# Softmax row factors through DRAM instead of through selection matmuls, and another order of POOL's splits

**Profile.** One profiled execution on the slowest core, in us unless ns is written; L12 is line 12 of the kernel. 1 busy time (PEld: TensorE's weight loads), 2 busy tenths in 40 slices (PEclk: granted clock), 3 DMA queues, 4 the chain that ended last, 5 costly groups with the idle time before them and its releaser, 6 DMA issues.

```text
span 1048.0 us, 17035 instructions
## 1 busy us (share of the span) xinstructions
PE 937.5 (89%) x5372; PEld 782.4 (75%) x5372; DVE 518.2 (49%) x1362; ACT 478.7 (46%) x1206; POOL 167.1 (16%) x157
## 2 busy tenths in 40 slices
PE   7899898989967899999999999999879779779785
PEld 4777676767755688888888888889877768768674
DVE  4777777777755743321131131122356664756662
ACT  3777777777754433211111011111336565556572
POOL 4434435253412000000000000000112020020000
PEclk8999999999997999999999999999988989889898
DMA  8545454444300133300000000000000001011111
GB/s 197 137 101 122 113 124 113 106 114 100 87 12 21 52 110 101 81 1 0 1 1 1 1 1 1 1 1 1 1 24 23 24 24 46 23 33 35 46 46 45
DMA packets 90532, 54.10 MB, mean 52 GB/s; under 512 B 67280, under 2 KB 75472, under 8 KB 90480
## 3 DMA queue, kind: packets, MB, share of 16 engines
q1 hardware_dynamic: 89280, 53.13, 19.7%
q10 hardware_dynamic: 1200, 0.30, 0.1%
HBM read 34.46 MB, written 4.79 MB: 37 GB/s over the span
## 4 chain that ended last, share of the span: by engine, by line
PE 72%; DVE 8%; issue 7%; POOL 6%; ACT 2%; DMA 2%; SPq 1%; POOLq 0%; DVEq 0%; ACTq 0%
PE slot L773 9%; PE slot L774 9%; PE slot L775 9%; PE ptp L773 6%; PE ptp L774 6%; PE ptp L775 6%; PE ptp L817 6%; PE O L843 5%; PE slot L797 4%; POOL cut L638 3%; PE slot L798 3%; PE slot L908 2%; DMA KX<-QK 2%; PE slot L872 2%; POOL cut L636 1%
## 5 line engine op out<-in xcount | busy, mean ns | idle before, releaser
L1118 ACT ACTIVATE Pb<-biased,row_min 64x576 f32<-64x576 f32 (+4 forms) x240 | 144.9, 604 | 132.0 <-DVE row_min L1392 129.7
L1278 ACT ACTIVATE hhi<-ptp 128x512 fp32r<-128x512 f32 (+1 forms) x80 | 44.4, 555 | 324.4 <-PE ptp L775 324.4
L1592 DVE SCALAR_TENSOR_TENSOR hlo<-ptp,hhi 128x512 fp32r<-128x512 f32 (+1 forms) x80 | 51.0, 638 | 282.6 <-ACT hhi L1278 282.6
L817 PE MATMUL ptp<-identf,Pb 128*128 128x128 f32 (+1 forms) x720 | 117.0, 272 | 30.3 <-issue 29.0
L797 PE MATMUL slot<-QK 128*128 128x288 f32 (+4 forms) x288 | 105.6, 371 | 24.2 <-DMA KX<-QK 19.1
L1403 DVE TENSOR_TENSOR PTlo<-ptp,PThi 128x320 fp32r<-128x320 f32 (+4 forms) x240 | 116.6, 487 | 16.4 <-ACT PThi L1131 11.5
L1392 DVE CUSTOM_DVE_ANT_0 biased<-slot,ncum 64x576 f32<-64x576 f32 (+4 forms) x160 | 86.6, 541 | 70.8 <-PE slot L801 60.5
L773 PE MATMUL slot<-hhi,w2hi 128*128 128x512 f32 (+1 forms) x320 | 117.8, 368 | 0.3 <-DVE hlo L1592 0.3
L775 PE MATMUL ptp<-uhi,w1lo 128*128 128x512 f32 (+1 forms) x320 | 117.7, 368 | 0.0
L773 PE MATMUL ptp<-uhi,w1hi 128*128 128x512 f32 (+1 forms) x320 | 117.7, 368 | 0.0
L775 PE MATMUL slot<-hhi,w2lo 128*128 128x512 f32 (+1 forms) x320 | 117.7, 368 | 0.0
(11 more groups left out here) (165 smaller groups left out, 1855.8 us busy)
## 6 DMA issues: line engine op xcount, KB each, us to landing
KX<-QK SPq DMA_DIRECT2D x48, 288.0 KB, 3.9
ncum<-neg_cum SPq DMA_DIRECT2D x32, 288.0 KB, 4.6
qkn<-in_q SPq DMA_DIRECT2D x32, 128.0 KB, 2.9
vn<-in_v SPq DMA_DIRECT2D x32, 128.0 KB, 3.7
w1raw<-in_moe_w_ch SPq DMA_DIRECT2D x16, 256.0 KB, 2.8
w2raw<-in_moe_w_ch SPq DMA_DIRECT2D x16, 256.0 KB, 3.1
out<-osb SPq DMA_DIRECT2D x16, 256.0 KB, 2.0
qkn<-in_k SPq DMA_DIRECT2D x30, 128.0 KB, 2.5
```

The source lines that it names most:

```text
L817: last = pe.transpose(ptp[n % 2][:, j * w:(j + 1) * w], Pb[i][0:w, j * P:(j + 1) * P], identf[0:w, 0:w])
L1118: act.activation(Pb[i][0:w, 0:n], biased[0:w, m % 2, 0:n], ACT.Exp, bias=row_min[0:w, m % 10:m % 10 + 1], scale=-1.0, accum_out=row_sum[u] ...
L1592: dve.scalar_tensor_tensor(out=hlo[f % 2][:, 0:n], in0=hidden_bank(c, f), scalar=0.0, in1=hhi[f % 2][:, 0:n], op0=ALU.max, op1=ALU.subtrac ...
```

**Old kernel.**

| what | value |
| --- | --- |
| measured time, median of 3 | 1050.15 us (1050.11 to 1052.22) |
| the profiled execution: its own time | 1050.81 us |
| its span | 1048.0 us |
| phase A, about | 0 to 314 us |
| mixer and feed-forward, about | 314 to 754 us |
| phase C, about | 754 to 1048 us |
| busy TensorE / VectorE / ScalarE / POOL | 937.5 / 518.2 / 478.7 / 167.1 us |
| chain that ended last: PE / issue / POOL / DMA | 72% / 7% / 6% / 2% |
| TensorE's waits for POOL's low part of q and k, 60 to 320 us | 10.6 us in 11 waits, the longest 1.1 us |
| six selection matmuls in phase A | about 0.8 us per pair |

**Reference program.**

```python
cum = np.cumsum(np.maximum(s, 0.0), axis=-1)
bias = -(cum[:, :, :, None] - cum[:, :, None, :])
scores = np.where(causal, -1e9, scale * q @ k.T + np.minimum(bias, 0.0))
attn = np.exp(scores - scores.max(-1, keepdims=True))
attn = attn / (attn.sum(-1, keepdims=True) + 1e-09)
x = attn @ v                                   # 4 batches, 8 heads
...                                            # mixer and feed-forward: x = u + relu(u @ w1) @ w2
for e in range(4):                             # experts, width 64
    a = np.exp(scores_e - scores_e.max(-1, keepdims=True)); a[causal] = 0
    a /= a.sum(-1, keepdims=True) + 1e-09
    out += gate[..., e:e+1] * (a @ (x @ wv[e])) @ wo[e]
```

**Patch.** Four things change together. POOL splits q and k before it splits V. The six selection matmuls, their two-bank PSUM unit and the selection matrix are gone; the ring is laid out without the unit. VectorE copies the transposed factors, ten rows of 128 floats (512 bytes), unsplit from PSUM to `invT`; before, ScalarE copied 64 rows and VectorE subtracted. SyncE's queue stores them to DRAM and, once they have landed, loads each head's row back into 64 partitions of `norm`. The store stands behind the exchange of K, the load behind the first `ncum` load (phase A) or at the first score tile of the second head (phase C).

```diff
             def values_a(d, kind):
                 for u in range(2):
                     pair = at(u, 2, d)
-                    if kind == "first" and u == 0:
+                    if kind != "last" or u == 0:
                         cut_pair(kind, u, d)
                     pool.wait_ge(v_in[u], at(48, 48, d))
                     dst = split_v(pool, phA, u, pair, vn[u][:, :, :, :], kind == "first")
                     pool.wait_ge(v_part, at(u + 1, 2, d))
                     pool.tensor_tensor(dst[1], vn[u][:, :, :, :], dst[0], ALU.subtract).then_inc(phA.v_split, 1)
-                    if kind == "first" and u == 0:
-                        select_rows(0)
-                    elif kind != "last" or u == 0:
-                        cut_pair(kind, u, d)
                     if exists(d, u - 2):
-                        part, less = (kind, 0) if u else ("middle", 1)
-                        scale_rows(at(u - 2, 2, d), u, units(phA, part, ("RB", u))[0], less, d)
+                        scale_rows(at(u - 2, 2, d), u)
...
+            def store_factors(ph, u, pair):
+
+                sp.wait_ge(ph.inv_rows, at(1, 1, pair))
+                hold(sp)
+                sp.dma_start(factors_dram[u].rearrange("h (t p) -> (h t) p", p=P), invT[:, :]).then_inc(ph.inv_stored, 16)
+
+            def load_norm(ph, u, pair, first=False):
+
+                sp.wait_ge(ph.inv_stored, at(16, 16, pair))
+                if not first:
+                    sp.wait_ge(ph.scaled, at(0, 1, pair))
+                hold(sp)
+                for h in range(2):
+                    sp.dma_start(norm[h * D:(h + 1) * D, :], factors_dram[u, h:h + 1, 0:S].to_broadcast([D, S])).then_inc(ph.norm_in, 16)
...
                     if more or u == 0:
                         exchange_k(phA, 1 - u, kind, d)
+                    if exists(d, u - 1):
+                        store_factors(phA, 1 - u, at(u - 1, 2, d))
+                    if more or u == 0:
                         load_ncum(at(u + 1, 2, d), 0, when_read(kind, ("S", u, 0, NT - 1), d))
+                    if exists(d, u - 1):
+                        load_norm(phA, 1 - u, at(u - 1, 2, d), kind == "first")
                     if more:
                         load_v(at(u + 2, 2, d), u)
...
+                    elif x[0] == "S" and x[2:] == (0, LAG + 1) and exists(d, x[1] - 1):
+                        store_factors(phC, 1 - x[1], at(x[1] - 1, 2, d))
+                    elif x[0] == "S" and x[2:] == (1, 0) and exists(d, x[1] - 1):
+                        load_norm(phC, 1 - x[1], at(x[1] - 1, 2, d), kind == "first")
...
-            for lo in [0, P, 2 * P, HALF, 3 * P, 4 * P]:
-                j = lo // P
-                hi = min((j + 1) * P, HALF if lo < HALF else S)
-                last = pe.matmul(slot_of(c)[:, lo // HALF, lo % HALF:lo % HALF + hi - lo], sel[:, j, :],
-                                 invT[:, lo - j * P:hi - j * P], start=lo % HALF == 0, stop=hi in (HALF, S))
-            last.then_inc(ph.filled, c.banks)
...
-            act.activation(invT[:, :], factor_rows[0:64, :], ACT.Copy).then_inc(ph.invT_hi, 1)
...
-            act.activation(two(norm[:, :]), slot_view(c), ACT.Copy).then_inc(ph.freed[c.bank], 1)
...
-        def dve_factor_rows(dve, ph, count):
-            dve.wait_ge(ph.invT_hi, count)
-            dve.tensor_tensor(invT[32:64, :], factor_rows[32:64, :], invT[32:64, :], ALU.subtract)\
-               .then_inc(ph.invT_lo, 1)
-
-        def dve_scale(dve, ph, d, pair, norm_at):
+        def dve_factor_rows(dve, ph, d, u, done, count):
+
+            dve.wait_ge(done, count)
+            if exists(d, u - 2):
+
+                dve.wait_ge(ph.inv_stored, at(16 * (u - 1), 32, d))
+            dve.tensor_copy(invT[:, :], factor_rows[0:2 * NT, :]).then_inc(ph.inv_rows, 1)
+
+        def dve_scale(dve, ph, d, pair):
 
             dve.wait_ge(ph.o_done, at(2 * pair + 2, 4, d))
-            wait_slot_read(dve, ph, *norm_at)
+            dve.wait_ge(ph.norm_in, at(32 * (pair + 1), 64, d))
             dve.tensor_tensor(y[:, :], summed[pair % 2][:, :], norm[:, :], ALU.mult).then_inc(ph.scaled, 1)
```

More of the change, by code:

```diff
@@ L98, in attention_moe_experts_kernel @@
     neg_cum_dram: bass.AP,
+    factors_dram: bass.AP,
     out: bass.AP,
@@ L160, in attention_moe_experts_kernel @@
     inv = sb("inv", [P, P], F32)
-    invT = sb("invT", [64, P], F32R)
-    sel = sb("sel", [64, NT, P], F32R)
+    invT = sb("invT", [2 * NT, P], F32)
     norm = sb("norm", [P, S], F32)
@@ L277, in attention_moe_experts_kernel @@
         burst_set = sem("burst_set")
-        consts, held, sel_made = sem("consts"), sem("held"), sem("sel_made")
+        consts, held = sem("consts"), sem("held")
         s_in, cum_step, cum_stored = sem("s_in"), sem("cum_step"), sem("cum_stored")
@@ L305, in attention_sems @@
             ph.inverted = sem(f"inverted{tag}")
-            ph.invT_hi = sem(f"invT_hi{tag}")
-            ph.invT_lo = sem(f"invT_lo{tag}")
+            ph.inv_rows = sem(f"inv_rows{tag}")
+            ph.inv_stored = sem(f"inv_stored{tag}")
+            ph.norm_in = sem(f"norm_in{tag}")
             ph.o_low = sem(f"o_low{tag}")
@@ L336, in size @@
                 return 1 if ORDER[x[3]] < NT - 1 else 2
-            return 2 if x[0] == "RB" or x in (("V", 0), ("OUT", 0)) else 1
+            return 2 if x in (("V", 0), ("OUT", 0)) else 1
         SEQ_A = []
@@ L345, in attention_moe_experts_kernel @@
             a, b, n = score[2 * u], score[2 * u + 1], natural(1 - u)
-            SEQ_A += [a[0], n[0], a[1], n[1], a[2], n[2], a[3], n[3], a[4], ("RB", 1 - u)]
+            SEQ_A += [a[0], n[0], a[1], n[1], a[2], n[2], a[3], n[3], a[4]]
             SEQ_A += [b[0], n[4], b[1], n[5], b[2], b[3], b[4]]
@@ L350, in attention_moe_experts_kernel @@
         phA.plan, phA.per, phA.per_bank = lay_ring(
-            SEQ_A, size, natural(0), lambda x: x != ("RB", 1),
-            lambda x: x[0:2] != ("N", 0), [("RB", 1)], BODIES_A)
+            SEQ_A, size, natural(0), lambda x: True, lambda x: x[0:2] != ("N", 0), [], BODIES_A)
         a, b, c, d_ = score
@@ L358, in attention_moe_experts_kernel @@
         Q, K = ([[(what, u, half) for half in range(2)] for u in range(2)] for what in "QK")
-        SEQ_C = [a[0], K[1][0], a[1], K[1][1], a[2], Q[1][0], a[3], Q[1][1], a[4], ("RB", 1)] + b
-        SEQ_C += [V[0], c[0], OUT[0], V[1], c[1], V[2], c[2], OUT[1], c[3], OUT[2], c[4], ("RB", 0)]
+        SEQ_C = [a[0], K[1][0], a[1], K[1][1], a[2], Q[1][0], a[3], Q[1][1], a[4]] + b
+        SEQ_C += [V[0], c[0], OUT[0], V[1], c[1], V[2], c[2], OUT[1], c[3], OUT[2], c[4]]
         SEQ_C += [d_[0], V[3], OUT[3], d_[1], OUT[4], V[4], d_[2]] + K[0] + [d_[3]] + Q[0] + [d_[4]]
@@ L364, in attention_moe_experts_kernel @@
         phC.plan, phC.per, phC.per_bank = lay_ring(
-            SEQ_C, size, V + K[0] + Q[0], lambda x: x != ("RB", 1) and x[0] != "OUT",
-            lambda x: x[0] != "V" and not (x[0] in "QK" and x[1] == 0), [("RB", 1)] + OUT, B)
+            SEQ_C, size, V + K[0] + Q[0], lambda x: x[0] != "OUT",
+            lambda x: x[0] != "V" and not (x[0] in "QK" and x[1] == 0), OUT, B)
         gate_step, gate_in, gate_exped = sem("gate_step"), sem("gate_in"), sem("gate_exped")
@@ L573, in _ @@
             bodies(sp, phA, feed)
+            store_factors(phA, 1, 2 * BODIES_A - 1)
+            load_norm(phA, 1, 2 * BODIES_A - 1)
             for f in range(2, FT):
@@ L600, in body_c @@
                         exchange_k(phC, x[1], kind, d)
+                    elif x[0] == "S" and x[2:] == (0, LAG + 1) and exists(d, x[1] - 1):
+                        store_factors(phC, 1 - x[1], at(x[1] - 1, 2, d))
+                    elif x[0] == "S" and x[2:] == (1, 0) and exists(d, x[1] - 1):
+                        load_norm(phC, 1 - x[1], at(x[1] - 1, 2, d), kind == "first")
             bodies(sp, phC, body_c)
-            for x, c in phC.plan["flush"][1:]:
+            store_factors(phC, 1, 2 * B - 1)
+            load_norm(phC, 1, 2 * B - 1)
+            for x, c in phC.plan["flush"]:
                 store(c, 0, x[1], B - 1)
@@ L650, in attention_constants @@
                     return
[L651 to L662, removed]
             pool.memset(identf[:, :], 0.0).then_inc(c_consts, 1)
@@ L699, in cut_pair, with scale_rows @@
                        at(c.end - less * phA.per, phA.per, d))
-            def scale_rows(pair, par, c, less, d):
+            def scale_rows(pair, par):
                 pool.wait_ge(phA.o_done, at(2, 2, pair))
-                pool.wait_ge(phA.freed[c.bank], at(c.read - less * phA.per_bank[c.bank], phA.per_bank[c.bank], d))
+                pool.wait_ge(phA.norm_in, at(32, 32, pair))
                 hold(pool)
@@ L709, in _ @@
             bodies(pool, phA, values_a)
-            scale_rows(2 * BODIES_A - 2, 0, units(phA, "last", ("RB", 0))[0], 0, BODIES_A - 1)
-            scale_rows(2 * BODIES_A - 1, 1, phA.plan["flush"][0][1], 0, 0)
+            scale_rows(2 * BODIES_A - 2, 0)
```

(59 more changed lines are left out.)

**Outcome.** Faster: a run takes 2.6% less time than it did.

The changed kernel takes 1023.66 us (median of 4, 1021.18 to 1024.05); its ratio to the kernel before is 0.9737, with a 95% interval of 0.9718 to 0.9756. The forecast was 1035 us, 1024 to 1044: the direction was right, and the gain of some 27 us (from 1050.15, or 1050.4 with a fourth run of the kernel before) is nearly twice the 15 us that were forecast.

The account below looks back on a forecast made before the run. The prediction took a loop of TensorE and POOL to bound the first attention stage. Its terms, -20 - 5 + 10 = -15 us, gave 1035 us, range 1024 to 1044, with chance 0.90 of being faster by over 0.2%.

Parts of the forecast that it names:

- The split of q and k off the path: First attention stage: splitting q and k ahead of V removes a wait of about 1 us per pair.
- The selection matmuls at 0.78 us, less 0.5 us given back: First attention stage, per pair: TensorE loses 0.78 us of selection matmuls; some 0.5 us comes back.
- The 0.5: First attention stage: some 0.5 us per pair given back, as TensorE with fewer fillers meets the VectorE and ScalarE softmax chain.
- Phase C, the experts' attention, at 5 us: Last attention stage: seven pairs lose matmuls of some 0.8 us, 5 us gained.
- The flushes at 10 us: End of each attention stage: unhidden store and load replace matmuls and copy, 5 us lost each, 10 in all.
- the 2.0 that I had taken: Both flushes: the store of the factors to DRAM takes about 2.0 us.
- the 4.6 us of the bias row's load: Both flushes: the broadcast load of the factors takes about 4.6 us.
- The risk that was named: Last stage: VectorE waits some 3 us per pair, SyncE's queue delays K's exchange; 25 us lost, 1055 us; slower: chance 0.06.
- -20 -5 +10: Whole kernel, us: 15 first-stage pairs gain 20, seven last-stage pairs gain 5, both flushes lose 10; sum -15.

**Why the prediction was wrong in size, though not in direction.**

**The main cause.** In phase A, the first attention stage, each pair of heads became 1.83 us shorter, 18.29 to 16.46 us, and 24.8 us of the net 25.8 us in the profiled spans lie there. Two causes add almost fully: POOL now splits q and k before V, and six selection matmuls of each pair are gone, as the row factors go through DRAM. Before, TensorE's transposes of the next q and k waited for POOL, which waited for TensorE's last products with V, split V, and only then split q and k: a loop through both engines. With POOL's order changed alone a pair took 17.31 us, 0.98 us less. With the factors' way through DRAM alone it took 17.17 us, 1.12 us less. The sum of both would be 2.10 us, and both together gave 1.83.

**The split of q and k off the path: right.** The forecast was 1.0 us per pair, and the change alone gave 0.98. In the changed kernel POOL idles for some 8.5 us in each pair until TensorE's transposes have read the old split, and the new one is done before TensorE asks for it.

**The selection matmuls at 0.78 us, less 0.5 us given back: the step that failed.** For leaving the old factor path I had counted 0.8 us of matmuls per pair and taken 0.5 off, because TensorE, with less work of its own, would meet the softmax chain of VectorE and ScalarE. That left 0.3 us. With q and k split first the path was worth 0.85 us (17.31 less 16.46), so that a pair gained 1.8 us where 1.0 + 0.8 - 0.5 = 1.3 was forecast. The 0.5 had no row behind it, and it was set against a term that was too small. Between the kernel with POOL's order alone and the changed one, TensorE's busy time fell by 1.17 us per pair (16.28 to 15.11, each from two pairs), not by 0.78, while its idle time rose by 0.35 us (1.03 to 1.38). Something was given back, then, but less than the 0.5 and from a larger sum. Putting six matmuls of the same shapes and their PSUM unit back into the changed kernel shows the same: 1.0 us more of busy time, 0.4 us less of idle time, and a pair longer by 0.61 us.

The idle time that grew stands before TensorE's transposes of the exponentials: from 50 to 265 us it was 15.1 us in the changed kernel, and 6.9 with the six matmuls put back. That fits a wait for the softmax chain, of which 1.7 us of VectorE and ScalarE work stand on the chain that ended last in one pair of the changed kernel. But the profile names no releaser there, and no run tested it. Nor was it separated why TensorE's busy time moved by more than the matmuls' 0.78 us, or what the 0.24 us are by which the whole old path costs more than the six matmuls: its small operations on VectorE and ScalarE, or the hold on its PSUM banks. ScalarE's copy of 0.67 us by itself costs nothing: put back alone it left the pair at 16.45 us.

That the two changes together gave 1.83 us and not 2.10 has a visible part: with the factors' new way alone TensorE's wait for POOL had already shrunk, from 11.5 to 7.8 us between 50 and 265 us, so the order had less left to win.

The Trainium skill, in "Perfetto Trace Analysis", section "Optimization Strategy", says to find the gaps on the engine that one optimizes and which semaphore ends them. This case's traces agree: TensorE was 89% busy over the span and POOL 16%, yet a wait that POOL ended was worth 0.98 us in each pair.

**Phase C, the experts' attention, at 5 us: the measured 8.7 us has a part that was not forecast.** With the new path and POOL's old order, which acts in phase A alone, the seven pairs took 215.5 us at a mean granted clock of 0.89, against 221.6 us at 0.90 before: the new path is worth 6.1 us, near the forecast. The other 2.6 us go with a more favourable granted clock (0.92) in the changed kernel's trace: one pair with the same work took 24.39 us at 1.00 and 26.37 us at 0.84.

**The flushes at 10 us: too dear.** They lost 4.6 us after phase A and 3.3 us after phase C, 7.9 together. From the transpose of the factors to the start of the scaling the first flush took 7.4 us, against 2.8 before. The store took 2.7 us in the first flush and 1.2 in the second, above and below the 2.0 that I had taken, but the load landed in 3.2 us where I had taken the 4.6 us of the bias row's load, which fills 128 partitions and 288 KB; a row for 64 partitions is half of that. The Trainium skill, in "DMA: Bandwidth & Descriptors", section "Anatomy of one DMA — SWDGE (gpsimd) path", gives a fixed cost of about 2.0 us for each DMA however small, for another way of issuing (from POOL). Here, on SyncE's queue, a store of only 5 KB took 2.7 us at one place and 1.2 at the other, so the two do not agree with one fixed cost.

**The risk that was named did not come.** I had feared that VectorE would wait for the factors' load in each pair of phase C, and that SyncE's queue would delay the exchange of K, to 1055 us. (The 25 us of loss that I gave for it, put on the forecast of 1035, would have been 1060.) VectorE waited for that load once in the whole run, 5.5 us in the last flush, as its waits show; TensorE's waits for the exchanged K in phase C were 10.7 us in three against 10.6 before:

```profile
DVE y L1427 <- DMA norm<-factors: 5.5, 1, 5.5
```

```profile
PE slot L810 <- DMA KX<-QK: 10.7, 3, 3.6
```

**In sum:** -20 -5 +10 was forecast, and -24.8 -8.7 +7.9 with -0.1 for the rest was measured. All three terms erred toward too small a gain, so that they added up instead of cancelling; 2.6 us of it go with the clock of phase C and were luck.

**What to carry to other kernels.**

Where two engines hand work to each other in a loop, look at the order of independent pieces on the less busy engine: the piece that the busiest engine asks for first should come first, and the small share of the span that the other engine is busy says nothing against it. For work removed from the bounding engine, forecast the fall of its busy time and the rise of its idle time as two terms, each from rows, and take something off for a next limit only by what rows show of that limit. A trip through DRAM of 5 to 7 us in place of some matmuls cost nothing visible in these loops, which have slack before the result's first use, and was paid once at each flush.

**What had not been expected of the hardware.**

The granted clock of TensorE differed between executions for the same work in phase C: the last pair took 24.39 us at 1.00 and 26.37 us at 0.84. A copy of 0.67 us per pair on ScalarE, in a loop where ScalarE was 80% busy (13.0 of 16.3 us), changed the period by 0.01 us. Six matmuls that take 0.78 us in a row changed TensorE's busy time by 1.0 us per pair and the period by 0.61 us.
